# Products on constant tiles in the waits of TensorE, in the rounds of a greedy expert assignment

## The chip, the cores and the metric

The kernel runs on one core of a Trainium2 chip. The metric is the device time in microseconds (us); lower is better. Three runs of the kernel before gave 1901.57, 1902.02 and 1906.11 us, median 1902.02.

## What is computed

The reference is a chain of three layers over 4 x 2496 = 9984 tokens of 256 values:

```python
X = np.fft.rfft(x, axis=1); y = np.fft.irfft(X * F[None], n=x.shape[1], axis=1)   # filter by frequency

logits = x @ w_gate                        # first expert layer: 8 experts, cap = N // 8 tokens each
for idx in np.argsort(-logits.flatten()):  # greedy: best (token, expert) pair first
    tok, e = idx // E, idx % E
    if assigned[tok] >= 0 or counts[e] >= cap:
        continue
    assigned[tok] = e; counts[e] += 1
out[mask] = np.maximum(x[mask] @ w1[e], 0) @ w2[e]     # per expert

expert_idx = argmax(cosine scores / tau)   # second expert layer, weighted by its softmax value
out[mask] = gate_w[mask, None] * (np.maximum(x[mask] @ w1[e], 0) @ w2[e])
```

The change lies in the greedy assignment only.

## The kernel before

The filter runs as products with cosine and sine tables (to about 380 us of the trace), then comes the greedy assignment `greedy_owner` (about 385 to 808 us), a slot table (`slot_table`, to 866 us), and the two expert layers (`experts_pass`, from 880 us to the end).

**The assignment.** All 9984 scores per expert lie in SBUF, 128 tokens by 88 columns and 8 experts. Instead of going through the sorted list, the kernel fills one expert in each of seven phases (`phase`; the eighth expert takes what is left): it looks for the score at which some expert's quota is reached, with a search in base 8. A phase has `ROUNDS` = 11 rounds, six on the high part of the score and five on the low part, and then a last comparison with two thresholds. A round goes to and fro between two engines, each step behind a semaphore of its own:

1. VectorE (DVE) compares all 88 columns with seven thresholds (`reached`, L697) and signals `compared`.
2. TensorE (PE) counts per expert and column: eight products of 77 columns, each with weights of its own (`cross`, L622, `psx`), and signals `crossed`.
3. DVE masks the diagonal of the counts (`masked`, L703, `folded`).
4. PE adds up over partitions: one product of 77 columns (L631, `psg`, `counted`).
5. DVE reduces (`count`, L712) and compares with what is still needed (`hit`, L713, `judged`).
6. PE unites the verdicts of the groups: one product of seven columns on the constant tile `huge` (L634, `psa`, `united`).
7. DVE adds the step to the search's base (`junk`, L715), and the next round begins.

In all phases but the first two, DVE has other work in a round: between its comparison (1) and its mask (3) it makes one piece of the low half of the split weights (`split`, `weights.low`, L1037), one in each of the eleven rounds and one behind the last comparison.

**Around it.** During the first two phases ScalarE (ACT) squares and sums all 32 weight tiles (`scan`, L962), which arrive over SP's queue (`scan_loads`, `load`, L944) in a ring of two buffers. The third phase waits for that: PE sums the squares (L649) behind `scanned`, and DVE's `scale_weights` (L780 on) waits for it. At the end of each phase PE makes the products of the gate with one expert's turned weights (`gate_products`, L993), 32 instructions, for which POOL's queue loads the 1024 KB tile `turned` (L985), one buffer, once the products before have read it. The eighth set comes after the last phase, and the block of the assignment ends behind it.

PE's program is written in the order in which it waits, and PE takes its instructions in that order.

Of the kernel before, what the change touches and what calls it, by code (L numbers as in the profile page):

```python
# [10 lines left out]
F32 = mybir.dt.float32  # L11
BF16 = mybir.dt.bfloat16
# [5 lines left out]
P = 128  # L18
# [516 lines left out]
def greedy_owner(nc, lg, ins, owner, weights, gate_w):  # L535
# [10 lines left out]
    with ExitStack() as ctx:  # L546
        def sb(name, shape, dt=F32):
            return ctx.enter_context(nc.sbuf_tensor("greedy_" + name, shape, dt))

        def sem(name):  # L550
            return ctx.enter_context(nc.semaphore("greedy_" + name))
# [19 lines left out]
        ones, trib, huge = sb("ones", [P, P], BF16), sb("trib", [P, P], BF16), sb("huge", [P, P], BF16)  # L571
# [6 lines left out]
        psa = ctx.enter_context(nc.psum_tensor("greedy_psa", [P, J], F32))  # L578
        psc = ctx.enter_context(nc.psum_tensor("greedy_psc", [P, 2, E], F32))
        pst = ctx.enter_context(nc.psum_tensor("greedy_pst", [P, 2, C], F32))  # L580
        chain_sem, const_in, ready = sem("chain"), sem("const_in"), sem("ready")
        compared, crossed, folded, counted = sem("compared"), sem("crossed"), sem("folded"), sem("counted")
        judged, united = sem("judged"), sem("united")
# [6 lines left out]
        @block.sync  # L590
        def _(sp):
            loads = ((avail, "valid"), (prt, "prio"), (trif, "tri"), (stp, "steps"), (diag, "diag"),
                     (own, "own"), (fold, "fold"), (mine, "mine"))
            for dst, src in loads:
                sp.dma_start(dst[tuple(slice(None) for _ in dst.shape)], ins[src]).then_inc(const_in, 16)
            weights.scan_loads(sp)
            weights.split_loads(sp, 0)
# [15 lines left out]
        @block.tensor  # L613
        def _(pe):
            pe.wait_ge(ready, 1)

            def cross(i, r, n):

                pe.wait_ge(compared, i * CROSSES + (r + 1))
                for k in range(C // CB):  # L620
                    cs = slice(k * CB, (k + 1) * CB)
                    last = nc.tensor.matmul(psx[0:M, 0:n, :], oh[:, k, :, :], reached[:, 0:n, cs],  # L622
                                            start=(k == 0), stop=(k == C // CB - 1))
                last.then_inc(crossed, 1)

            def phase(i):
                for r in range(ROUNDS):
                    cross(i, r, J)

                    pe.wait_ge(folded, i * ROUNDS + (r + 1))  # L630
                    nc.tensor.matmul(psg[:, :, :], fold16[:, :], masked[:, :, :], start=True, stop=True).then_inc(counted, 1)  # L631

                    pe.wait_ge(judged, i * ROUNDS + (r + 1))
                    nc.tensor.matmul(psa[:, :], huge[:, :], hit[:, :], start=True, stop=True).then_inc(united, 1)  # L634
                cross(i, ROUNDS, 2)
                pe.wait_ge(spread_ok, i + 1)
                nc.tensor.matmul(psc[:, :, :], onesf[:, :], spread[:, :, :], start=True, stop=True).then_inc(total, 1)
                pe.wait_ge(tied, i + 1)
                nc.tensor.matmul(pst[:, 0, :], trib[:, :], tie[:, :], start=True, stop=True)
                nc.tensor.matmul(pst[:, 1, :], ones[:, :], tie[:, :], start=True, stop=True).then_inc(tie_counted, 1)  # L640

            def phase_and_gate(i):
                phase(i)
                weights.gate_products(pe, i, gate_w, psq)

            with pe.Fori(0, SCALED_AFTER) as i:
                phase_and_gate(i)
            pe.wait_ge(weights.scanned, weights.scans)
            nc.tensor.matmul(pss[:, :, :], ones_p[:, :], weights.sums[:, :, :], start=True, stop=True).then_inc(summed, 1)  # L649
            with pe.Fori(SCALED_AFTER, E - 1) as i:  # L650
                phase_and_gate(i)
            weights.gate_products(pe, E - 1, gate_w, psq)

        @block.vector
        def _(dve):
            V = nc.vector
            step = Chain(dve, chain_sem)
# [14 lines left out]
            step(V.memset(needg[:, :], float(CAP)))  # L672
            step(V.tensor_copy(work[:, :, :], lg[:, :, :]))
            step(V.memset(junk[:, :], 0.0))
            V.memset(reached[:, :, :], 0.0).then_inc(ready, 1)
            dve.wait_ge(ready, 1)

# [1030 lines left out]
def build(nc, ins, out):  # L1708
# [5 lines left out]
    with ExitStack() as keep:  # L1714
# [11 lines left out]
        with ExitStack() as first:  # L1726
# [5 lines left out]
            def prefetch(eng):  # L1732
                for dst, src in small:
# [7 lines left out]
                               ((ins["moe_w1"], ins["moe_w2"]), (ins["moe2_w1"], ins["moe2_w2"])))  # L1741
        prepare_gate(nc, ins["moe2_expert_emb"], ins["ident"], gate_w, route, ins["moe2_tau"], ins["prio"], ins["base"], ins["tri"], ins["iota"][0:1, 0:PAIRS2])
        greedy_owner(nc, lg, ins, owner, weights, gate_w)
        slot_table(nc, "first", owner, NCOL, T1, ins["shift1"], token_plus, ins["tri"], ins["iota"], route.token, idx1, route.far, route.filled)
        ident16 = sb("ident16", [P, P], F16)
# [31 lines left out]
```

## Time and profile before

| | |
|---|---|
| median of three runs | 1902.02 us |
| the profiled execution | 1910.7 us, span 1908.9 us |
| mean granted TensorE clock | 0.827 of full speed |
| assignment, first comparison to last products' end | 396.6 to 806.0 us |
| granted clock from 365 us to 880 us | 0.50 |

The profile is of one execution. Its times count in us from the span's start. A row of the timeline gives the start, how long the instructions took, the engine, the line, what is written from what, how many, and in brackets how long the engine had been idle and what it waited for. PEld is the load of a product's weights, PE the product itself; the record of a product runs until its result has arrived, so records of neighbours overlap, and the distance from start to start tells how fast they follow each other. PEclk, the granted clock, is 1.00 at 2.4 GHz and 0.50 at 1.2 GHz.

### The profile page before, as it was taken

To read this page: it belongs to the slowest core of one execution; us is meant where nothing else is said; L and a number is where in the kernel's file an instruction comes from. 1 tells how busy PE (TensorE), PEld (TensorE's weight loads), DVE (VectorE), ACT (ScalarE), POOL (GpSimd) and SP (SyncE) were. 2 spreads that over 40 slices of the span, in tenths; PEclk is the share of its full clock that TensorE was granted. 3 is DMA by queue.
4 is the path that set the end of the run, shared out by engine and by line. 5 is a ranking of instruction groups with operands and counts; after the bars stand their busy time and mean duration, and the time that the engine had idled before them with its cause. 6 is when DMAs were issued, how large, how long until landed. Compare 5 with 4: busy or idle time off the path is not lost. (4 is left out here: it accounts for less than half of the span.)

```text
span 1908.9 us, 35980 instructions
## 1 busy us (share of the span) xinstructions
PE 1424.3 (75%) x11222; PEld 1156.4 (61%) x11223; DVE 1100.7 (58%) x2832; ACT 645.7 (34%) x961; POOL 329.6 (17%) x404
## 2 busy tenths in 40 slices
PE   1659969724333343466999999999289999999997
PEld 0223337513333233465888888888279999999996
DVE  0113413256677787594666777776565665666663
ACT  0101112155411011002555555555344444444442
POOL 1000000000000000003344444443212222222222
PEclk8779989755555555557999999999699999999999
DMA  9755557488622212002111222232511111111110
GB/s 182 229 197 176 186 158 237 136 290 287 219 88 66 88 66 88 24 1 77 34 46 47 68 87 87 88 87 82 149 42 49 51 50 45 45 50 46 45 45 4
DMA packets 91721, 192.88 MB, mean 101 GB/s; under 512 B 10469, under 2 KB 59642, under 8 KB 89844
## 3 DMA queue, kind: packets, MB, share of 16 engines
q1 hardware_dynamic: 76356, 146.98, 24.6%
q0 software_dynamic: 15296, 45.00, 7.7%
q8 instruction: 41, 0.67, 0.2%
q14 instruction: 28, 0.23, 0.0%
HBM read 138.02 MB, written 56.28 MB: 102 GB/s over the span
## 5 line engine op out<-in xcount | busy, mean ns | idle before, releaser
L1360 PE MATMUL two_psy<-down_high,two_hT 128*128 x1472 | 360.1, 273 | 1.2 <-DVE two_hT L1503 1.2
L1343 PE MATMUL two_psh<-two_xT,up_high 128*128 128x256 f16 x1472 | 358.9, 274 | 0.9 <-DVE two_xT L1512 0.9
L1360 PE MATMUL one_psy<-down_high,one_hT 128*128 (+1 forms) x1280 | 317.1, 276 | 1.0 <-DVE one_hT L1503 1.0
L1343 PE MATMUL one_psh<-one_xT,up_high 128*128 128x256 f16 x1280 | 314.2, 274 | 0.8 <-DVE one_xT L1512 0.8
L1343 PE MATMUL two_psh<-two_xT,up_low 128*128 128x256 f16 x736 | 201.3, 274 | 0.0
L1360 PE MATMUL two_psy<-down_low,two_hT 128*128 x736 | 200.7, 273 | 0.0
L622 PE MATMUL greedy_psx<-greedy_reached,greedy_best_open 128*88 128x77 bf16 (+1 forms) x672 | 67.6, 272 | 165.6 <-DVE greedy_reached L697 165.6
L1360 PE MATMUL one_psy<-down_low,one_hT 128*128 (+1 forms) x640 | 176.7, 276 | 0.0
L1343 PE MATMUL one_psh<-one_xT,up_low 128*128 128x256 f16 x640 | 175.3, 274 | 0.0
L622 PEld LDWEIGHTS greedy_psx<-greedy_reached,greedy_best_open 128*88 128x88 bf16 x672 | 55.6, 187 | 173.0 <-DVE greedy_reached L697 173.0
L1503 DVE TENSOR_TENSOR two_hT<-two_hid,two_hT 128x1024 f16<-128x1024 f32 x92 | 112.4, 1221 | 82.9 <-ACT two_hT L1407 82.9
L1343 PEld LDWEIGHTS two_psh<-two_xT,up_high 128*128 x1472 | 144.3, 98 | 17.6 <-issue 1.1
L1360 PEld LDWEIGHTS two_psy<-down_high,two_hT 128*128 128x128 f16 x1472 | 144.0, 98 | 17.9 <-issue 1.7
L1406 ACT ACTIVATE two_hid<-two_psh 128x1024 f32<-128x1024 f32 x92 | 93.1, 1012 | 175.1 <-PE two_psh L1343 175.1
L1503 DVE TENSOR_TENSOR one_hT<-one_hid,one_hT 128x1024 f16<-128x1024 f32 x80 | 98.2, 1227 | 83.2 <-ACT one_hT L1407 83.2
L985 POOL DMA_DIRECT2D turned<-in_moe_w_turned x8 | 5.7, 707 | 780.5 <-PE greedy_psq L993 411.4
L1360 PEld LDWEIGHTS one_psy<-down_high,one_hT 128*128 128x128 f16 x1280 | 125.2, 98 | 19.7 <-DVE one_hT L1503 1.5
L1343 PEld LDWEIGHTS one_psh<-one_xT,up_high 128*128 (+1 forms) x1280 | 125.6, 98 | 15.4 <-DVE one_xT L1512 1.1
L1406 ACT ACTIVATE one_hid<-one_psh 128x1024 f32<-128x1024 f32 x80 | 81.6, 1020 | 111.0 <-PE one_psh L1343 104.3
L1281 POOL DMA_INDIRECT out<-two_yr,two_sidx x92 | 104.7, 1138 | 51.4 <-POOL two_sidx L1277 37.4
L172 PE MATMUL ps<-xt,ct 117*120 117x512 f32 (+1 forms) x88 | 55.0, 791 | 64.1 <-DMA ct<-in_c 64.1
L1254 POOL DMA_INDIRECT one_xg<-y_scratch,one_gidx x80 | 91.2, 1140 | 45.9 <-POOL one_gidx L1250 33.7
(269 smaller groups left out, 2611.9 us busy)
## 6 DMA issues: line engine op xcount, KB each, us to landing
stage<-in_moe_w SPq DMA_DIRECT2D x64, 1024.0 KB, 5.4
two_xg<-x_scratch SPq DMA_DIRECT2D x46, 265.0 KB, 2.8
zr<-z_scratch SPq DMA_DIRECT2D x20, 512.0 KB, 3.9
u_scratch<-ut SPq DMA_DIRECT2D x20, 512.0 KB, 2.9
z_scratch<-zt SPq DMA_DIRECT2D x21, 480.0 KB
uc<-u_scratch SPq DMA_DIRECT2D x21, 480.0 KB
xt<-in_x SPq DMA_DIRECT2D x21, 468.0 KB
y_scratch<-yt SPq DMA_DIRECT2D x21, 468.0 KB
```

Of the source, the lines that this page charges most:

```text
L172: last = nc.tensor.matmul(ps[g][0:q_n * NC, h * 512:(h + 1) * 512], ct[s][0:q_n * NJ, g, 0:q_n * NC], xt[s][0:q_n * NJ, 2 * h:2 * h + 2, g ...
L622: last = nc.tensor.matmul(psx[0:M, 0:n, :], oh[:, k, :, :], reached[:, 0:n, cs], start=(k == 0), stop=(k == C // CB - 1))
L985: eng.dma_start(self.turned[:, :].rearrange("p (k f) -> p k f", k=2), turned[e].rearrange("(k p) f -> p k f", p=P)).then_inc(self.turned_i ...
L1254: nc.gpsimd.indirect_dma_start(xg[s][:, q, :], None, src, bass.IndirectOffsetOnAxis(gidx[s][:, q:q + 1], 0), bounds_check=last_x, oob_is_e ...
L1281: nc.gpsimd.indirect_dma_start(dst, bass.IndirectOffsetOnAxis(sidx[s][:, q:q + 1], 0), yr[s][:, q, :], None, bounds_check=last_y, oob_is_e ...
L1343: last = nc.tensor.matmul(psh[:, j, :], weights.up[a][:, bass.ds(e, 1), k * F + j * P:k * F + (j + 1) * P].rearrange("p o f -> p (o f)"), ...
L1360: last = nc.tensor.matmul(psy[:, q, 0:W], hT[s][:, a, j, q * P:(q + 1) * P], weights.down[b][:, bass.ds(e, 1), j, 0:W], start=(j == 0 and ...
L1406: nc.scalar.activation(hid[f][:, :, :], psh[:, js, :], ACT.Relu, scale=HIDDEN_SCALE).then_inc(relu_done, 1)
L1503: V.tensor_tensor(hT[s][:, 1, js, :], hid[f][:, :, :], hT[s][:, 0, js, :], ALU.subtract).then_inc(h_split, 1)
```

## The change

PE gets a tile `busy` of ones, 128 x 512 in bf16, and a PSUM tile `psi` that no one reads. After each of its three steps in a round it issues products of `huge` with `busy` into `psi`, without a semaphore: one of 384 columns behind the cross products, one of 512 behind the fold, three of 512 behind the union. They stand in all 77 rounds; the last comparison of a phase has none behind it. DVE fills `busy` once at the start.

```diff
@@ greedy_owner
+        psi = ctx.enter_context(nc.psum_tensor("greedy_psi", [P, 512], F32))
+        busy = sb("busy", [P, 512], BF16)
@@ block.tensor
+            def keep_busy(times, n):
+
+                for _ in range(times):
+                    nc.tensor.matmul(psi[:, 0:n], huge[:, :], busy[:, 0:n], start=True, stop=True)
+
             def phase(i):
                 for r in range(ROUNDS):
                     cross(i, r, J)
+                    keep_busy(1, 384)
 
                     pe.wait_ge(folded, i * ROUNDS + (r + 1))
                     nc.tensor.matmul(psg[:, :, :], fold16[:, :], masked[:, :, :], start=True, stop=True).then_inc(counted, 1)
+                    keep_busy(1, 512)
 
                     pe.wait_ge(judged, i * ROUNDS + (r + 1))
                     nc.tensor.matmul(psa[:, :], huge[:, :], hit[:, :], start=True, stop=True).then_inc(united, 1)
+                    keep_busy(3, 512)
                 cross(i, ROUNDS, 2)
@@ block.vector
             step(V.memset(junk[:, :], 0.0))
+            step(V.memset(busy[:, :], 1.0))
             V.memset(reached[:, :, :], 0.0).then_inc(ready, 1)
```

## Rows read from the trace of the kernel before

**Rows 1.** Stretch, length, busy PE, PEld, DVE, ACT, POOL (count), PEclk, DMA share, GB/s.
```profile
517.00:780.00 263.00, 102.52 (x725) 80.55 (x725) 204.16 (x578) 31.49 (x29) 2.81 (x4) 0.50 0.22 72
```

**Rows 2.** Timeline of one round with a weight split, to the next round's comparison.
```profile
579.77 0.86 DVE L697 SCALAR_TENSOR_TENSOR greedy_reached<-greedy_key,greedy_base,greedy_steps 128x616 bf16<-128x616 f32 x1
580.54 0.75 DVE L1037 SCALAR_TENSOR_TENSOR down_low<-stage,weight_scale,down_high 128x512 f16<-128x512 f32 x1
...
580.68 0.81 PE L622 MATMUL greedy_psx<-greedy_reached,greedy_best_open 128*88 128x77 bf16 x8 [1.22 <-DVE greedy_reached L697]
...
581.52 0.24 DVE L703 TENSOR_TENSOR greedy_masked<-greedy_psx,greedy_diag 88x77 f16<-88x77 f32 x1 [0.24 <-PE greedy_psx L622]
...
581.82 0.25 PE L631 MATMUL greedy_psg<-greedy_masked,greedy_fold 88*128 88x77 f16 x1 [0.33 <-DVE greedy_masked L703]
...
582.67 0.19 PE L634 MATMUL greedy_psa<-greedy_hit,greedy_huge 128*128 128x7 bf16 x1 [0.60 <-DVE greedy_hit L713]
...
583.16 0.86 DVE L697 SCALAR_TENSOR_TENSOR greedy_reached<-greedy_key,greedy_base,greedy_steps 128x616 bf16<-128x616 f32 x1
```

**Rows 3.** Waits of DVE for PE in the last five phases: us in total, times, longest.
```profile
DVE greedy_count L712 <- PE greedy_psg L631: 18.9, 55, 0.3
...
DVE greedy_junk L715 <- PE greedy_psa L634: 15.7, 55, 0.3
DVE greedy_masked L703 <- PE greedy_psx L622: 13.8, 59, 0.2
```

**Rows 4.** Timeline at the end of the weight scan, between second and third phase.
```profile
503.71 1.91 ACT L962 ACTIVATE stage<-stage 128x2048 f32<-128x2048 f32 x1 [2.95 <-DMA stage<-in_moe_w]
504.67 0.71 POOL L985 DMA_DIRECT2D turned<-in_moe_w_turned  x1 [56.28 <-PE greedy_psq L993]
...
506.43 0.19 DVE L780 TENSOR_REDUCE norm<-greedy_pss 128x4 f32<-128x32 f32 x1 [5.16 <-PE greedy_pss L649]
```

**Rows 5.** ScalarE's scan around the earlier load of turned weights (issued at 447.67).
```profile
449.39 1.91 ACT L962 ACTIVATE stage<-stage 128x2048 f32<-128x2048 f32 x1 [1.49 <-DMA stage<-in_moe_w]
...
454.86 1.91 ACT L962 ACTIVATE stage<-stage 128x2048 f32<-128x2048 f32 x1 [3.46 <-DMA stage<-in_moe_w]
```

**Rows 6.** The scan's line as a whole: durations, first and last start.
```profile
L962 ACT ACTIVATE stage<-stage x32: 1909/1910/1912, 386.5 to 503.7; 128x2048 f32<-128x2048 f32 x32
```

**Rows 7.** Timeline, products of 352 columns back to back at clock 0.50.
```profile
814.64 0.50 PE L852 MATMUL first_pso<-first_ownb,first_ones 128*128 128x352 bf16 x1
...
814.93 0.50 PE L851 MATMUL first_psw<-first_ownb,first_trib 128*128 128x352 bf16 x1
```

**Rows 8.** Timeline, eight transposes at clock 0.50 and at clock 1.00.
```profile
1385.18 1.04 PE L1324 MATMUL two_psx<-ident,two_x 128*128 128x128 f16 x8 [32.54 <-DVE two_x L1485]
...
893.34 0.62 PE L1324 MATMUL one_psx<-ident,one_x 128*128 128x128 f16 x8 [2.30 <-DVE one_x L1485]
```

**Rows 9.** The first transpose of each of these, alone (busy us, mean ns).
```profile
L1324 PE MATMUL two_psx<-ident,two_x 128*128 128x128 f16 x1 | 0.3, 289 | 32.5 <-DVE two_x L1485 32.5
...
L1324 PE MATMUL one_psx<-ident,one_x 128*128 128x128 f16 x1 | 0.2, 230 | 2.3 <-DVE one_x L1485 2.3
```

**Rows 10.** Stretches in which the clock rose, held, fell or stayed (columns as in Rows 1).
```profile
828.00:864.00 36.00, 36.00 (x170) 36.00 (x170) 36.00 (x170) 0.00 (x0) 0.00 (x0) 0.50 0.00 0
880.00:886.00 6.00, 5.10 (x31) 3.52 (x30) 3.15 (x8) 0.91 (x2) 2.87 (x4) 0.50 0.15 45
887.00:893.00 6.00, 4.05 (x38) 3.37 (x35) 2.82 (x7) 3.47 (x5) 0.68 (x1) 1.00 0.15 44
...
360.00:365.00 5.00, 3.77 (x23) 3.41 (x22) 1.33 (x2) 0.37 (x1) 0.00 (x0) 0.55 0.63 196
```

**Rows 11.** Timeline of a phase's last comparison.
```profile
780.82 0.40 DVE L697 SCALAR_TENSOR_TENSOR greedy_reached<-greedy_key,greedy_base,greedy_steps 128x176 bf16<-128x176 f32 x1
...
781.28 0.76 PE L622 MATMUL greedy_psx<-greedy_reached,greedy_best_open 128*88 128x22 bf16 x8 [0.76 <-DVE greedy_reached L697]
782.08 0.18 DVE L703 TENSOR_TENSOR greedy_masked<-greedy_psx,greedy_diag 88x22 f16<-88x22 f32 x1 [0.20 <-PE greedy_psx L622]
```

## The prediction

> **What bounds the kernel now.** I read the clock and busy times by stretches first, then the timeline of a round, then the chain of waits at both ends of the assignment. In the last five of the seven phases PE has 103 us of product records in 263 us, and the granted clock is 0.50, 1.2 GHz, all the time [rows 1]. No engine is full; the time is a dependence that goes to and fro. One round takes 3.39 us from comparison to comparison [rows 2]: DVE compares from 579.77, PE's eight products run from 580.68 to 581.49, the mask starts at 581.52, the fold product at 581.82, the union at 582.67, and the next comparison at 583.16. The table of waits says what PE costs in it: over the 55 rounds DVE waits 13.8 us for the cross products (0.24 us each), 18.9 us for the fold (0.34) and 15.7 us for the union (0.28) [rows 3]. These 48 us are all that a faster PE could ever take from these phases, and nothing of it comes from less work: the change adds products only. It can bring time in one way, if PE's clock goes to 2.4 GHz, and cost time in one way, if a filler is still running when a real product could start.
>
> **What is hidden anyway: the first two phases.** DVE is done with the second phase and then idles 5.16 us until the scan of the weights has ended and its sums have been added; the release is PE's L649 behind ACT's last scan [rows 4]. The scan is paced by its loads: 32 scans of 1.91 us start over 117.2 us, one in 3.78 us, and ACT waits for DMA between them [rows 6]. So whatever the 22 rounds of the first two phases gain or lose (up to 5.16 us of loss) goes into that wait, and so does the one fill of `busy`, a DVE instruction of some tenths of a microsecond at the start. Only the last five phases count, 55 rounds and five last comparisons.
>
> **Do the fillers fit, clock at 0.50?** Their price: products of 352 columns follow each other every 0.29 us at this clock, with other weights each time [rows 7], so 512 columns cost 0.29 x 512 / 352 = 0.42 us and 384 columns 0.32 us. Weight loads don't show in that distance. Behind the cross products there is 581.82 - 581.49 = 0.33 us, which just holds 0.32. Between fold and union there is 0.85 us for 0.42. From the union (582.67) to the next cross products (583.16 + 0.91 = 584.07) there is 1.40 us; three fillers are 1.27, and start about 0.1 behind the union: they end at 584.04. All three fit, the third by a hair, so I take no loss in a round; the other end of this cost is among the rivals. At the last comparison they do not fit: it has 176 instead of 616 elements, and PE could start 0.46 us behind it [rows 11], while the fillers end 0.88 behind it. That delays the cross products by 0.42 us, and the mask, which starts 0.04 us behind their end, as well. Five times 0.42 is 2.1 us lost, if the clock stays down. At full clock the three fillers take 0.65 us, and nothing is late.
>
> **What a full clock would bring in a round.** Eight transposes of 128 columns take 1.04 us at 0.50 and 0.62 us at 1.00 [rows 8]; the first one alone goes from 289 to 230 ns [rows 9]. So columns and their distances halve, while what a lone product takes beside its columns hardly moves.
> - Cross products: 0.81 us with seven distances of about 0.08. The transposes' gain scaled by columns, 0.42 x 77 / 128 = 0.25, is the lower bound; halving the distances and a shorter last product, 0.27 + 0.07 = 0.34, is the upper one. But the mask must also wait for the weight split on DVE, which ends at 581.29: there the 0.24 us of idle time end [rows 2, 3]. DVE's next instruction may start some 0.08 us before the record of the one before ends, as the split does behind the comparison (580.54 against 580.63). So the gain here lies between 0.24 and 0.32; I take 0.28.
> - Fold: 0.059 us for 128 columns [rows 9] is 0.036 for 77. Union: its seven columns give under 0.01. Together 0.04 to 0.07; I take 0.05.
> - The Trainium skill, page "TensorE: Matmul & The Clock Gate", section "Single matmul latency", gives (219 + N) / 1.2 ns for a lone product of N columns at the low and (398 + N) / 2.4 ns at the high clock. The traced 0.25 and 0.19 us agree with the low formula (247 and 188 ns); by the high one fold and union would save 0.05 and 0.02 us, and the sum below would be about 1 us larger.
>
> That makes 0.33 us for a filled round at full clock, 3.06 instead of 3.39, with 0.28 and 0.39 as bounds.
>
> **How many rounds.** Between phases PE has long pauses, so I let each phase start at 0.50. The expert stage began with dense products, was still at 0.50 over its first six microseconds, and was at 1.00 from 887 [rows 10]. I take two rounds of each eleven as lost to that: 5 x 9 = 45 rounds, times 0.33 = 14.9 us. The last comparison at full clock gains the 0.20 us before its mask [rows 11] and about 0.1 in the fp32 products behind it: five times 0.3 = 1.5 us. The gate products after a phase are taken at 0.50 as before: PE idles before them. The eighth set would bring at most a microsecond in the assignment's end, not counted.
>
> **What it collides with.** Faster first phases end about 22 x 9/11 x 0.4 = 7 us earlier, so POOL's load of turned weights moves from 504.67, just behind the last scan's arrival [rows 4], to about 497, among the last weight loads. The earlier such load, at 447.67, stretched one distance of the scan from 3.78 to 5.47 us [rows 5, 6]. The scan would end 1.7 us later, and the third phase with it.
>
> **Sum with a rising clock:** -14.9 - 1.5 + 1.7 = -14.7 us. The durations are of the profiled execution (1910.7 us, span 1908.9, mine against it: 1896.0). That execution is 8.7 us above the median of the runs; nothing in the difference depends on which, so I take it off the median: 1902.0 - 14.7 = 1887.3, say 1888. With the bounds of a round and one to three rounds lost per phase it is 1884 to 1892.
>
> **The forecast (chance 0.40): the clock rises in each phase and stays up.** For it: a filled round at 0.50 streams 2432 filler columns, 2.03 us of full-array product, beside 700 columns of its own, much like the dense bf16 products in front of which the clock rose at 880 to 886. And in 887 to 893 it held at 1.00 although PE idled 2.30 us before 893.34 [rows 8, 10]; a filled round at full clock has no gap over 0.7 us. Against it is the first rival.
>
> **Rival 1 (0.36): the clock never rises.** The slot table is the warning: from 828 to 864 PE's records cover all of 36 us, and the clock stayed at 0.50 [rows 10]. Records that touch aren't enough; those fp32 products are held up by their weight loads. A filled round has, besides, real pauses of about 0.8 us in all. Then only the loss at the last comparisons is left: 1902.0 + 2.1 = 1904. The change would not do what it is there for, and the time would be the same within what is measurable.
>
> **Rival 2 (0.16): up and down.** At full clock the same fillers take half the time, so PE is at work far less of each round than at the low one: about 1.3 of 3.06 us. In 360 to 365 the clock fell although PE's records cover 3.77 of 5 us [rows 10]; small products did not hold it. If the filled rounds behave so, the clock falls, the fillers fill the round again, it rises, and so on. With half of the 45 rounds at full clock it is -7.5 - 0.8 + 0.9 + 1.0 for late last comparisons = -6.4 us: 1895.6. The Trainium skill describes this as "HAM oscillation" in the same page: idle gaps between bursts re-throttle PE, again and again. By that rule the 0.6 us gap at the round's end would have to be long enough; the row at 893 speaks against it.
>
> **Rival 3 (0.08), slower: PE is blocked when DVE is ready.** PE takes its instructions in order, and the third filler ends 0.03 us before the next cross products could start. If each filler costs its weight load as well (a record of 0.10 us), three take 1.57 us and the cross products of every round start 0.27 us late, the fold 0.1 as well: 55 x 0.37 = 20 us, plus 3.5 at the last comparisons, 1926 at the most. It decides from 0.43 us per filler on. Against it: the 0.29 us distance with changing weights [rows 7]. A loss of 0.1 us per round gives 1902 + 5.5 + 2.5 = 1910.
>
> **The numbers.** What tells this kernel from no change is about 0.3%, 5.7 us. The forecast and nearly all of rival 2 are faster by more (0.55 of their 0.56); rival 1 and the rest of rival 2 are within (0.37); rival 3 is slower (0.08). So faster 0.55, same 0.37, slower 0.08. The time of the likeliest case is 1888, its own range 1884 to 1892. The range that holds 8 in 10 has to reach over rival 2 to rival 1 and leaves out rival 3 and the upper tail of the gains: 1884 to 1906.
>
> **What would show it.** The granted clock in the stretch 517 to 770: near 0.9 for the forecast, 0.50 for rival 1, between for rival 2. DVE's wait for the cross products in the last phases: from 0.24 to under 0.1 us per round; for rival 3 it grows instead. Rounds of 3.06 us. DVE's wait before L780 grows from 5.16 to about 14 us while the scan's end moves little; if it doesn't grow, the first phases gained nothing. The prediction is wrong if the clock is up and the rounds are no shorter, or if the rounds lengthen at 0.50.

## The result

The changed kernel takes 1890.06 us (median of six runs, 1887.17 to 1894.33) against 1901.8 us before in the same comparison: a ratio of 0.9937, interval 0.9922 to 0.9953, 11.8 us less. A second comparison gave 0.9935 (0.9916 to 0.9954). The change does the one thing by which it could bring time: the clock rises. It does not stay up, though.

The profile after is of an execution of 1889.06 us, span 1887.2. The first fence shows four stretches of the third phase's rounds (510.12 to 546.30) in the form of [rows 1]:

```profile
510.10:516.00 5.90, 4.34 (x25) 1.95 (x26) 4.36 (x11) 0.70 (x1) 0.00 (x0) 0.50 0.00 0
516.20:533.00 16.80, 9.80 (x77) 4.06 (x78) 13.19 (x40) 2.19 (x2) 0.00 (x0) 1.00 0.16 62
533.20:539.90 6.70, 5.77 (x30) 2.14 (x30) 4.83 (x15) 0.00 (x0) 0.00 (x0) 0.50 0.50 159
540.10:550.10 10.00, 5.37 (x43) 2.31 (x41) 8.35 (x30) 2.19 (x2) 0.00 (x0) 1.00 0.13 38
```

The clock is at 0.50 for the first two rounds, at 1.00 for 17 us, falls, and is up again 7 us later. Over the rounds of the last five phases, one row each:

```profile
510.10:546.30 36.20, 24.62 (x162) 9.90 (x165) 27.73 (x81) 5.07 (x5) 0.00 (x0) 0.82 0.17 58
563.90:599.50 35.60, 22.61 (x162) 9.30 (x165) 27.68 (x82) 4.38 (x4) 0.00 (x0) 0.90 0.19 62
617.10:652.80 35.70, 23.11 (x161) 9.51 (x165) 27.67 (x81) 4.38 (x4) 0.00 (x0) 0.89 0.26 88
670.50:706.60 36.10, 24.56 (x161) 9.88 (x165) 27.69 (x81) 6.56 (x6) 0.00 (x0) 0.82 0.26 87
724.30:760.50 36.20, 24.99 (x162) 10.01 (x165) 27.76 (x82) 2.19 (x2) 0.00 (x0) 0.81 0.10 29
```

Before, the way from the first to the last comparison of a phase took 38.4 us at 0.50. The timeline of the changed kernel, with a filled round at 0.50 (from 567.33) and one at full clock (from 570.72), answers to [rows 2]:

```profile
566.88 1.44 PE L622 MATMUL greedy_psi<-greedy_busy,greedy_huge 128*128 128x512 bf16 x3
...
567.33 0.86 DVE L708 SCALAR_TENSOR_TENSOR greedy_reached<-greedy_key,greedy_base,greedy_steps 128x616 bf16<-128x616 f32 x1
...
568.24 0.81 PE L629 MATMUL greedy_psx<-greedy_reached,greedy_best_open 128*88 128x77 bf16 x8
...
568.85 0.52 PE L622 MATMUL greedy_psi<-greedy_busy,greedy_huge 128*128 128x384 bf16 x1
569.09 0.23 DVE L714 TENSOR_TENSOR greedy_masked<-greedy_psx,greedy_diag 88x77 f16<-88x77 f32 x1 [0.24 <-PE greedy_psx L629]
...
570.72 0.86 DVE L708 SCALAR_TENSOR_TENSOR greedy_reached<-greedy_key,greedy_base,greedy_steps 128x616 bf16<-128x616 f32 x1
571.49 0.75 DVE L1048 SCALAR_TENSOR_TENSOR down_low<-stage,weight_scale,down_high 128x512 f16<-128x512 f32 x1
...
571.63 0.54 PE L629 MATMUL greedy_psx<-greedy_reached,greedy_best_open 128*88 128x77 bf16 x8 [0.36 <-DVE greedy_reached L708]
...
572.21 0.24 DVE L714 TENSOR_TENSOR greedy_masked<-greedy_psx,greedy_diag 88x77 f16<-88x77 f32 x1
...
573.80 0.86 DVE L708 SCALAR_TENSOR_TENSOR greedy_reached<-greedy_key,greedy_base,greedy_steps 128x616 bf16<-128x616 f32 x1
```

The pause between the two searches, in the third phase (the last filler ends at 529.58):

```profile
528.77 0.81 PE L622 MATMUL greedy_psi<-greedy_busy,greedy_huge 128*128 128x512 bf16 x3
...
531.19 0.54 PE L629 MATMUL greedy_psx<-greedy_reached,greedy_best_open 128*88 128x77 bf16 x8 [1.61 <-DVE greedy_reached L708]
```

PE idles 1.61 us there, and the clock fell at the end of the round that follows. At 0.50 the round takes 3.39 us as before: the cross products stand 0.91 us behind the comparison, no later than they did. At full clock they take 0.54 instead of 0.81, the mask follows without idle time, right as the split's record ends (572.24), and the round takes 3.08. The waits of DVE for PE from 500 to 764 us, against [rows 3]:

```profile
DVE greedy_count L723 <- PE greedy_psg L639: 17.3, 55, 0.3
DVE greedy_junk L726 <- PE greedy_psa L643: 15.3, 55, 0.3
...
DVE greedy_masked L714 <- PE greedy_psx L629: 4.0, 17, 0.2
```

Nearly all of the gain in waits is in the cross products, 13.8 to 4.0 us; fold and union gave 1.6 and 0.4. A part of it does not show as a wait: the mask now starts before the split's record has ended.

To compare executions without what varies ahead of them I use **the stretch**: from DVE's first instruction behind the weight scan to the start of the last gate product. In the profile after it is 500.05 to 784.5, 284.4 us, read from these two rows (a timeline row, and the row of the tile `psq` with its first and last start):

```profile
500.05 0.19 DVE L791 TENSOR_REDUCE norm<-greedy_pss 128x4 f32<-128x32 f32 x1 [7.71 <-PE greedy_pss L659]
...
L1004 PE MATMUL greedy_psq<-gate_w,turned x256: 361/361/383, 434.1 to 784.5; 128*128 128x8 f32 x128
```

Before, it was 506.43 to 805.6, 299.2 us. So the stretch is 14.7 us shorter: 12.4 us in the rounds and 2.3 us at the five last comparisons and behind them. The median is 11.8 us lower, with 9 to 15 inside its interval. A stretch comes from one profiled execution, a median from several, so the two need not agree.

### The profile page after: what moved, and what is told of

It is laid out like the page before. It is cut to its first block and busy times, and to the rows that moved or that the text cites. A ratio compares the mean times of both kernels' runs of the same rounds, so it can differ in the third digit from the quotient of the medians.

```text
span 1887.2 us, 36730 instructions
## 1 busy us (share of the span) xinstructions
PE 1498.6 (79%) x11586; PEld 1155.0 (61%) x11608; DVE 1099.0 (58%) x2833; ACT 645.5 (34%) x961; POOL 330.5 (18%) x404
## 5 line engine op out<-in xcount | busy, mean ns | idle before, releaser
L629 PE MATMUL greedy_psx<-greedy_reached,greedy_best_open 128*88 128x77 bf16 (+1 forms) x672 | 51.5, 229 | 104.2 <-DVE greedy_reached L708 103.3
L629 PEld LDWEIGHTS greedy_psx<-greedy_reached,greedy_best_open 128*88 128x88 bf16 x672 | 40.9, 142 | 149.2 <-DVE greedy_reached L708 149.2
L622 PE MATMUL greedy_psi<-greedy_busy,greedy_huge 128*128 128x512 bf16 (+1 forms) x364 | 129.6, 429 | 0.0
```

The costliest lines, as they stand in the source:

```text
L622: nc.tensor.matmul(psi[:, 0:n], huge[:, :], busy[:, 0:n], start=True, stop=True)
```

## The experiments

All twelve runs, with their stretch; the ratio is to the kernel before. The last column gives in how many of the filled phases the clock fell behind the sixth round, in the one profile of each.

| run | us | ratio (interval) | stretch, us | falls |
|---|---|---|---|---|
| changed kernel, first profile | 1890.1 | 0.9937 (0.9922 to 0.9953) | 284.4 | 6 of 7 |
| `again` | 1895.8 | 0.9935 (0.9916 to 0.9954) | 283.3 | 5 of 7 |
| `gap` | 1892.7 | 0.9926 (0.9907 to 0.9945) | 283.2 | 1 of 7 |
| `pre` | 1890.9 | 0.9915 (0.9895 to 0.9935) | 282.2 | 7 of 7 |
| `both` | 1891.0 | 0.9916 (0.9891 to 0.9941) | 280.6 | 1 of 7 |
| `late_only` | 1890.3 | 0.9903 (0.9887 to 0.9919) | 284.7 | 5 of 5 |
| `early_only` | 1908.8 | 1.0003 (0.9991 to 1.0015) | 298.8 | 2 of 2 |
| `three_only` | 1908.4 | 1.0002 (0.9989 to 1.0015) | 300.5 | never up |
| `no384` (one run) | 1906.9 | | 300.3 | never up |
| `strip` (one run) | 1905.2 | | 298.7 | irregular |
| `five` | 1893.4 | 0.9940 (0.9916 to 0.9964) | 286.6 | 1 of 7 |
| `best` | 1885.2 | 0.9896 (0.9872 to 0.9919) | 280.0 | 1 of 5 |
| `before_twice` (one run) | 1904.3 | | 298.9 | |

The kernel before had medians of 1901.8 to 1907.7 us beside them, so times of different rows are compared by ratio only.

**The marks.** `before_twice` is the kernel before, `again` the changed one, both without an edit.

> The kernel before once more, for its stretches: from the third phase's start (DVE's first instruction behind the weight scan) to the end of the last gate products 299.5 us as in the first profile, all rounds 3.40 us. Theory: what differs between two executions of one kernel lies ahead of the third phase (filter stages and scan), by several us. Rival: the assignment's last five phases vary too.

Stretch 298.9 against 299.2 us, 299.1 on average: what varies from run to run lies elsewhere. The first comparison started between 390.0 and 400.4 us in the fourteen profiles.

> The changed kernel once more, as the mark for the others. Theory (the clock rises behind the second round of each phase and mostly falls once, around the pause between the two searches): about 1890 us against 1902 before; rounds of 3.08 us at full clock and 3.40 at 0.50; one fall in most phases. Rival (the pattern of the first profile was chance): falls at other rounds, or none.

Rounds of 3.07 to 3.08 and 3.39 to 3.40 us as expected, and the clock fell in five of seven phases, in the first or second round behind the pause. Where it fell only for part of a round, that round took 3.09 to 3.36.

**Filling the pause.** Between its two searches (behind the sixth round) DVE has 1.06 us of other work.

```diff
-                    keep_busy(3, 512)
+                    keep_busy(5 if r == HIGH_ROUNDS - 1 else 3, 512)
```

> Two more 512-column fillers behind the sixth round, where DVE pauses 1.06 us for the second search. Theory: the pause lets the clock fall, so with it filled each phase stays at full clock from its third round on; some 1.5 rounds in each of the last five phases gain 0.32 us, 2 to 2.5 us less than the changed kernel. Rival (a filled round at full clock is itself too thin to hold the clock): the falls stay, somewhere between rounds 5 and 9, and the time is that of the changed kernel.

The rounds of the last five phases, in the form of the five rows above:

```profile
510.00:545.50 35.50, 24.07 (x166) 9.51 (x167) 27.63 (x81) 5.18 (x5) 0.00 (x0) 0.90 0.17 60
563.20:598.70 35.50, 23.41 (x167) 9.43 (x167) 27.63 (x82) 4.37 (x4) 0.00 (x0) 0.93 0.20 62
616.30:651.90 35.60, 23.87 (x167) 9.47 (x167) 27.68 (x82) 4.38 (x4) 0.00 (x0) 0.91 0.26 88
669.50:704.90 35.40, 23.14 (x167) 9.34 (x167) 27.65 (x81) 6.56 (x6) 0.00 (x0) 0.93 0.27 89
722.50:758.70 36.20, 25.96 (x166) 10.13 (x167) 27.73 (x82) 2.19 (x2) 0.00 (x0) 0.82 0.09 29
```

Four of five hold full clock from the third round on, the fifth falls in the second round behind the pause. Over all kernels that were lifted by full-array fillers of the changed kernel's size, 25 of 28 phases fell with the pause open and 3 of 19 with it filled (`five` is left out). So the pause causes most of the falls, as the theory said; why three phases fell in spite of the filling is open. The stretch gained only 1.2 us against the first profile and 0.1 against `again`, less than the expected 2 to 2.5: one of the five phases here still had a fall, and `again` had fewer falls than the first profile. In time it can't be told from the changed kernel.

**Warming up ahead of a phase.** Sixteen fillers at the start of `phase`, in front of its first cross products:

```diff
             def phase(i):
+                keep_busy(16, 512)
```

> Sixteen 512-column fillers ahead of each phase's first cross products, in the time in which DVE looks for the best open expert. Theory: the first two rounds of a phase run at 0.50 only because PE was idle before, so they gain 0.32 us each, 5 x 2 x 0.32 = 3.2 us less than the changed kernel. Rival (it comes too early in the third phase, which starts later, or costs where it is still running when the first comparison is done): 0 to 3 us more than the changed kernel, with the first cross products late.

The third and the fourth phase:

```profile
514.00:550.10 36.10, 25.52 (x164) 9.96 (x165) 27.68 (x81) 4.38 (x4) 0.00 (x0) 0.82 0.18 59
567.80:603.00 35.20, 22.57 (x165) 8.99 (x165) 27.62 (x81) 4.38 (x4) 0.00 (x0) 0.95 0.20 62
```

From the fourth phase on all starts are at full clock and the first two rounds take 3.08 us; the falls behind the pause stay, seven of seven. The third phase gains nothing: its fillers run right behind the sums of squares, while DVE needs another 10 us to its first comparison. So the gain is for four phases, and the stretch is 2.2 and 1.1 us shorter than in the two profiles of the changed kernel.

**Both.**

> Both additions together. Theory: the gains add to 5 to 5.5 us against the changed kernel, about 1885 us, all rounds of 3.08 us. Rival: one makes the other needless (a phase that starts at full clock holds it anyway, or the falls move to other rounds), and it is no better than the better one of the two.

The stretch is 280.6 us, 3.8 and 2.7 us below the changed kernel's, and at least the sum of what each brings alone (3.4 and 1.2 us): the two add up. It is less than the 5 to 5.5 us expected, as the third phase still starts at 0.50 and one of the last five phases falls. The time, 0.9916, is no better than that of `pre`; here the scan took 4 us more than usual (below).

**Which phases count.** `phase` gets a factor `fill` for the fillers, 0 or 1.

```diff
             with pe.Fori(0, SCALED_AFTER) as i:
-                phase_and_gate(i)
+                phase_and_gate(i, 0)
...
             with pe.Fori(SCALED_AFTER, E - 1) as i:
-                phase_and_gate(i)
+                phase_and_gate(i, 1)
```

> Fillers in the last five phases only. Theory (the first two phases are hidden behind the weight scan, and faster ones push the second load of turned weights into the scan): the same time as the changed kernel or up to 2 us less; DVE's wait for the sums of squares back at about 5 us; 284 to 285 us from there to the last gate products. Rival (the first two phases count): 5 to 7 us more than the changed kernel.

> Fillers in the first two phases only. Theory: no gain, 0 to 2 us slower than the kernel before (the earlier load of turned weights stretches the scan by up to 1.7 us), and DVE waits 8 us or more for the scan. Rival (the first two phases count): 5 to 6 us faster than before.

`early_only` has the two values exchanged. Its first two phases run at a mean clock of 0.82, the others at 0.50, and DVE then waits for the scan; the third row is that wait:

```profile
394.70:484.50 89.80, 56.88 (x374) 26.95 (x374) 56.36 (x182) 47.98 (x48) 0.71 (x1) 0.82 0.85 287
514.60:779.00 264.40, 102.75 (x726) 80.62 (x726) 205.11 (x583) 30.62 (x28) 2.81 (x4) 0.50 0.21 72
...
504.58 0.19 DVE L791 TENSOR_REDUCE norm<-greedy_pss 128x4 f32<-128x32 f32 x1 [11.35 <-PE greedy_pss L659]
```

Two faster phases and no gain, 1.0003; the wait of 5.16 us [rows 4] has become 11.35. `late_only` has the whole gain, with a wait of 6.10 us. Its ratio even lies below both of the changed kernel's, with intervals that hardly touch, though its stretch is the same (284.7). A price of the early fillers would have to lie ahead of the third phase. There the profiles show none on average: from first to last scan start it was 117.8 us in the seven profiles with faster first phases (114.7 to 122.1) and 118.0 in the six without (117.2 to 119.1), `strip` left out. What they show is spread, of 7 us and as large as any price in question, and one case of it in `again`, where the turned weights' load was issued 1.3 us ahead of the last but one scan:

```profile
504.07 1.91 ACT L973 ACTIVATE stage<-stage 128x2048 f32<-128x2048 f32 x1 [0.53 <-DMA stage<-in_moe_w]
...
511.15 1.91 ACT L973 ACTIVATE stage<-stage 128x2048 f32<-128x2048 f32 x1 [5.08 <-DMA stage<-in_moe_w]
...
502.73 0.70 POOL L996 DMA_DIRECT2D turned<-in_moe_w_turned  x1 [53.20 <-PE greedy_psq L1004]
```

The last scan came 7.08 us behind the one before, instead of 3.78. The medians lean the other way. The gain by the ratio can be set against the gain of the stretch (against 299.1): 12.0 and 14.7 us for the changed kernel. In all seven runs with faster first phases it is smaller, by 0.7 to 3.4 us; in the three without that have a ratio (`late_only`, `best`, `three_only`) it is larger, by 0.7 to 4.1. Nearly all of these differences are within the intervals, so a price of the early fillers of some microseconds is suggested but not shown.

**How much filling it takes.** `three_only` leaves out the 384-column filler and the one behind the fold; `no384` leaves out the 384-column filler alone.

> Only the three fillers behind the union in each round, 1536 of 2432 columns. Theory A (the clock wants nearly all of the filling): it stays at 0.50 in all phases, rounds of 3.40 us, 1904 us, with the last comparison of each phase 0.4 us late. Theory B (there is room to spare): the clock rises as in the changed kernel, 1890 us.

> The changed kernel without the 384-column filler behind the cross products. Theory A (the filled round has room to spare): the clock rises in each phase, perhaps with more falls. Theory B (it has none; the change just reaches what lifts the clock): it stays at 0.50, rounds of 3.40 us, the stretch from the sums of squares to the last gate products 300 to 301 us.

The third phase of each:

```profile
513.80:552.20 38.40, 26.28 (x142) 11.73 (x143) 27.94 (x81) 6.13 (x6) 0.00 (x0) 0.50 0.17 55
```

```profile
511.60:550.00 38.40, 29.62 (x149) 11.99 (x153) 27.92 (x82) 6.34 (x6) 0.00 (x0) 0.50 0.17 55
```

Neither ever left 0.50 in any of its seven phases, in the one profile of each, and the stretch is 1.4 and 1.2 us longer than before (299.1): the loss at the five last comparisons. With one filler of 384 columns fewer per round there is no gain at all. The two runs also settle another explanation: fillers in every round without the higher clock bring nothing, so the gain is the clock's. Whether a filler left out elsewhere in the round would do the same was not tried.

**A quarter of the array.** The fillers use 32 columns of weights:

```diff
-                    nc.tensor.matmul(psi[:, 0:n], huge[:, :], busy[:, 0:n], start=True, stop=True)
+                    nc.tensor.matmul(psi[0:32, 0:n], huge[:, 0:32], busy[:, 0:n], start=True, stop=True)
```

> The changed kernel with fillers of the same lengths, but with 32 instead of 128 columns of weights, a quarter of the array. Theory A (what lifts the clock is how much of the array is at work): it stays at 0.50, 300 to 301 us for the stretch, rounds of 3.40 us. Theory B (it is only how long something streams): it rises as with the changed kernel, 284 us.

Neither theory holds as stated. PE's timeline of the third phase's first two rounds shows a side effect:

```profile
515.09 0.25 PE L639 MATMUL greedy_psg<-greedy_masked,greedy_fold 88*128 88x77 f16 x1
515.27 0.61 PE L622 MATMUL greedy_psi<-greedy_busy,greedy_huge 128*32 128x512 bf16 x1
515.94 0.19 PE L643 MATMUL greedy_psa<-greedy_hit,greedy_huge 128*128 128x7 bf16 x1
516.06 1.46 PE L622 MATMUL greedy_psi<-greedy_busy,greedy_huge 128*32 128x512 bf16 x3
```

A narrow filler starts 0.12 to 0.18 us behind the full-width product before it, a full-width one 0.05 (566.83 and 566.88 in the changed kernel). With that the fillers are late, and rounds at 0.50 take 3.53 instead of 3.40 us. The clock did rise in every phase, but only in the third to the eleventh round instead of around the end of the second, and in three phases it fell again. What the width of the array does and what the added gaps do can't be separated here.

**Blocking.**

```diff
-                    keep_busy(3, 512)
+                    keep_busy(5, 512)
```

> Five fillers behind the union in every round instead of three, in all phases. Theory (PE takes its products in order, so fillers that don't fit at 0.50 hold the cross products up; at full clock five take 1.08 us and fit): the first two rounds of a phase take 4.1 to 4.2 instead of 3.4 us, the rest 3.08 us, with no fall in a phase; 5 x 2 x 0.75 = 7.5 us lost, 2.5 gained, so 5 us more than the changed kernel. Rival (blocking keeps the rounds long throughout): 1915 us or more.

The third phase, second round, at 0.50: PE's products and DVE's mask behind them.

```profile
511.53 2.29 PE L622 MATMUL greedy_psi<-greedy_busy,greedy_huge 128*128 128x512 bf16 x5
...
511.98 0.86 DVE L708 SCALAR_TENSOR_TENSOR greedy_reached<-greedy_key,greedy_base,greedy_steps 128x616 bf16<-128x616 f32 x1
...
513.62 0.79 PE L629 MATMUL greedy_psx<-greedy_reached,greedy_best_open 128*88 128x77 bf16 x8
...
514.44 0.24 DVE L714 TENSOR_TENSOR greedy_masked<-greedy_psx,greedy_diag 88x77 f16<-88x77 f32 x1 [0.94 <-PE greedy_psx L629]
```

The cross products start 1.64 us behind the comparison instead of 0.91, and the round takes 4.10 us: real products do queue behind fillers. But this strikes one round per phase, not two. The first has no fillers of its own ahead of it; the second takes 3.40 to 4.10 us; ahead of the third the clock is up. All later rounds, the sixth with its pause aside, take 3.08 us, but for one behind a fall. The stretch is 2.2 and 3.3 us longer than the changed kernel's two, not 5, and the ratio is the same as its own.

**A better version.** Fillers in the last five phases only, the pause filled, sixteen ahead of each phase, and sixteen more behind the sums of squares, so that they reach up to the third phase's first comparison.

> Fillers in the last five phases only, sixteen ahead of each of them, two more in the pause between the searches, and sixteen more behind the sums of squares for the third phase. Theory: every round of these phases at full clock, 34.9 us from the first to the last comparison of a phase; 281 us or a little less from the sums of squares to the last gate products; about 3.5 us less than the changed kernel, 0.989 to 0.991 of before. Rival (the extra fillers are late for the third phase, or the clock falls in spite of them): 282 to 285 us for that stretch, and no better than the run with both additions.

```profile
511.00:545.90 34.90, 21.22 (x163) 8.83 (x167) 27.59 (x81) 6.11 (x6) 0.00 (x0) 1.00 0.20 61
...
721.30:756.80 35.50, 23.72 (x163) 9.46 (x167) 27.63 (x81) 2.19 (x2) 0.00 (x0) 0.90 0.10 30
```

Four phases are at full clock from the first to the last round (34.9 us); the fifth has one fall, which the theory had not expected. The stretch is 280.0 us, 19 us below the kernel before, and the ratio 0.9896 beats the kernel before clearly and the changed one by 0.4 per cent, with intervals that hardly overlap (it ends at 0.9919, theirs begin at 0.9922 and 0.9916). What the added fillers have in this is not shown: `late_only`, which only drops the early ones, has 0.9903 (0.9887 to 0.9919), and the times can't tell the two apart. That `best` is 4.7 us shorter in its stretch rests on one profile of each.

## Why the prediction held, and where it did not

**The forecast time** was 1888, the measured 1890.06. The case behind it, a clock that rises and stays up, did not happen: it rose in each phase and fell in six of seven, which is between the forecast and rival 2. The forecast had named its own sign, a granted clock near 0.9 in the stretch 517 to 770, with rival 2 between that and 0.50. It was 0.78:

```profile
517.00:770.00 253.00, 154.75 (x994) 82.94 (x1006) 206.31 (x597) 30.62 (x28) 2.81 (x4) 0.78 0.22 75
```

That the time still fell into the likeliest case's own range is in part luck. The gain per round was right and the falls were short; but in the sum 2.5 us too much in the rounds stand against 0.8 too little at the last comparisons and a loss of 1.7 at the scan that no average of the profiles shows. The other signs came as named: DVE's wait for the cross products is 0.07 us per round, and a round takes 3.08.

- **No engine is full, only the to and fro counts, and the first two phases are hidden: shown.** `early_only` gained nothing and `late_only` everything.
- **A filled round costs nothing at 0.50: shown.** 3.39 us, three fillers 0.43 us apart, ended in time by a hair. The last comparison's loss was taken as 5 x 0.42 = 2.1 us; `three_only` and `no384` have 1.4 and 1.2.
- **0.33 us gained in a round at full clock: 0.32.** Cross products 0.26 to 0.28 (the split's end at 581.29 is where DVE's 0.24 us of idle time begin, not where they end; the bounds drawn from it held), fold 0.03 to 0.04, union about 0.01. In the first two phases, without a split, it was also 0.32 where I had put 0.4, so they ended 5 us earlier and not 7.
- **45 of 55 rounds at full clock: the term that was mis-sized.** Two rounds at each phase's start are right, and `pre` shows the idle time ahead as their cause. The falls were missing from the sum. The rounds of the last five phases are 12.4 us shorter in the first profile, which is 39 rounds' worth, and 13.7 in `again`, 43 rounds'. I had looked at the 0.6 us gap at the end of a round and not at the pause between the searches: DVE's 1.06 us of other work were there to be read in the trace of before, and with them PE's gap is 1.61 us at full clock. Rival 2 had the mechanism, yet put it into every round and so took half of them as lost.
- **What spoke against a fall was one execution.** The forecast leaned on a clock that held although PE idled 2.30 us before 893.34 [rows 8, 10]. `before_twice` is the same kernel, and there the clock fell at the end of the same gap, and the same eight transposes took 1.04 instead of 0.62 us:

```profile
880.00:886.50 6.50, 4.42 (x41) 3.71 (x38) 2.96 (x7) 3.61 (x5) 0.82 (x1) 1.00 0.13 40
886.80:889.80 3.00, 3.00 (x19) 2.39 (x20) 1.90 (x2) 0.76 (x1) 1.90 (x3) 0.50 0.12 29
...
886.71 1.04 PE L1324 MATMUL one_psx<-ident,one_x 128*128 128x128 f16 x8 [2.29 <-DVE one_x L1485]
```

  At this place the clock fell in 4 of the 14 profiles. The last of [rows 10] was misread as well: a mean clock of 0.55 from 360 to 365 means that it fell within the first half microsecond, so nearly all of those 3.77 us came behind the fall. Ahead of it PE's records covered everything:

```profile
355.00:360.00 5.00, 5.00 (x37) 3.39 (x35) 1.33 (x2) 1.65 (x2) 0.00 (x0) 1.00 0.50 117
```
- **1.7 us for the load that meets the scan: not shown.** One scan end in `again` was stretched, but the average of the scan did not move, and DVE's wait grew to 7.71 us in the first profile, not to 14 (it was 14.54 in `again`). The medians allow for such a price, as said under `late_only`. Inside the stretch I had predicted 16.4 us (14.9 and 1.5), and 14.7 and 15.9 were measured: 2.5 and 1.2 too much in the rounds, 0.7 to 0.8 too little at the last comparisons. That the sum of the forecast is 14.7 as well is chance, since the 1.7 us in it lie outside the stretch.
- **Rival 1 was nearer than its place in the forecast shows.** `no384`, one filler of 0.32 us less per round, is rival 1 in full: 1.2 us lost in the stretch. The slot table was a fair warning, the dense expert products a fair hope, and I could read nothing in the trace of before that decided between them.
- **Rival 3's mechanism is real, its price a matter of size:** it struck with five fillers, not with three.
- **The formula of the Trainium skill** ("TensorE: Matmul & The Clock Gate", "Single matmul latency") would have had fold and union gain 0.07 us together; the waits of DVE for them fell by 2.0 us over 55 rounds, 0.04 each, or about 0.05 per round at full clock. The transposes' row was the nearer guide. What the same page of the Trainium skill describes as "HAM oscillation", idle gaps between bursts that throttle PE again, resembles the falls: here a gap of 1.61 us per phase went ahead of them, while with it filled the 0.6 us gaps of the rounds alone did not bring the clock down in 16 of 19 phases.

## What to carry to other kernels

A stage that only passes small results to and fro can gain from products that nobody reads, if they lift TensorE's clock; read first what a round would gain from it, what the stage is hidden behind, and whether every filler ends before the next real product at the low clock. Fill the longest gap too, since one gap of 1.6 us per phase undid part of what the regular filling had won. Judge a fall or a hold of the clock by several executions, as it can go either way at the same gap. And count only the phases that the end waits for: the same filling brought nothing where a load set the pace.

## What the runs showed of the hardware

- A little filling more or less decided all or nothing: with the five fillers of a round the clock rose in every phase, without the one of 384 columns in none of seven.
- At full clock it held over the 0.6 us gaps of the rounds and fell in 25 of 28 phases behind the one of 1.6 us. Behind a gap of 2.3 us at the start of the first expert layer it held in 10 of 14 profiles and fell in 4. It held in the first profile of the kernel before and fell in its second, so one profile does not show what a gap does.
- A product with 32 columns of weights starts 0.12 to 0.18 us behind a full-width one, a full-width filler 0.05 us, and rounds with narrow fillers took 3.53 instead of 3.40 us at 0.50: narrow fillers are not cheaper.
